# The last expert's last three output projections, token tile by token tile

### Which function is being tuned?

```python
def _attn_ref(q, k, v, alpha):            # 4 batches, 8 heads, 768 steps, 48 wide
    for t in range(S):
        state = alpha[:, :, t, :, None] * state + einsum(k[:, :, t], v[:, :, t])
        y[:, :, t] = einsum(q[:, :, t], state)

def _moe_ref(x, w_gate, w1, w2):          # 3072 tokens, D 384, 8 experts of 384 tokens each, F 1024
    # tokens go to experts greedily by logit, at most 384 to each
    for e in range(E):
        out[assigned == e] = np.maximum(x[assigned == e] @ w1[e], 0.0) @ w2[e]

def _moe2_ref(x, w_gate, w_val, w_out):   # 3072 tokens, 384 -> 1536 -> 384
    g = x @ w_gate
    silu = g * (1.0 / (1.0 + np.exp(-g)))
    val = x @ w_val
    return silu * val @ w_out
```

### Which lines change?

In the last expert alone, the last three blocks (9, 10 and 11; a, b and c in the code) are handled otherwise. TensorE makes the gate and value products of block 10 and then of block 11, with no projection between them. Then the nine pieces of the three projections follow, in an order that completes token tile 0 after four pieces, tile 1 after six and tile 2 after nine. Since three gated products then live at once, that of the last block is written to x's first chunk of tiles, `x_high` and `x_low`, which the last expert no longer reads by then. The number of matmuls, copies and stores is the same.

```diff
--- before.py
+++ after.py
@@ -1709,6 +1709,12 @@
         def by_k(bank):
             return bank[:, 0:K1 * P].rearrange("p (k c) -> p k c", k=K1)
 
+        def gated_product(j, last):
+
+            if last and j == GC - 1:
+                return x_high[:, 0, :], x_low[:, 0, :]
+            return u_high[:, j % 2, :], u_low[:, j % 2, :]
+
         def sync(sp):
             def expert(p):
 
@@ -1868,7 +1874,7 @@
                     act.activation(act_out[:, j % 2, :], ps_up[j % 2][0][:, 0:CAP],
                                    ACT.Sigmoid).then_inc(sigm_ready, 1)
                     act.wait_ge(gated_ready, GC * e + j + 1)
-                    act.copy(u_high[:, j % 2, :], ps_up[j % 2][0][:, 0:CAP]).then_inc(u_high_ready, 1)
+                    act.copy(gated_product(j, last)[0], ps_up[j % 2][0][:, 0:CAP]).then_inc(u_high_ready, 1)
                     if j in AHEAD and not last:
                         split_high(e + 1, AHEAD[j])
                     for k in () if last else TURN.get(j - 1, ()):
@@ -1940,7 +1946,8 @@
                     dve.tensor_tensor(ps_up[j % 2][0][:, 0:CAP], act_out[:, j % 2, :], ps_up[j % 2][1][:, 0:CAP],
                                       ALU.mult).then_inc(gated_ready, 1)
                     dve.wait_ge(u_high_ready, n)
-                    dve.tensor_tensor(u_low[:, j % 2, :], ps_up[j % 2][0][:, 0:CAP], u_high[:, j % 2, :].bitcast(F32),
+                    high, low = gated_product(j, last)
+                    dve.tensor_tensor(low, ps_up[j % 2][0][:, 0:CAP], high.bitcast(F32),
                                       ALU.subtract).then_inc(u_low_ready, 1)
                     route(e + 1, FC + j, last)
                     for k in () if last else TURN.get(j - 1, ()):
@@ -2032,15 +2039,31 @@
                                      z_low_ready if starting else None, K1 * e + k + 1)
                     mm.then_inc(ready, 1)
 
+            def project_tile(e, j, t, last=False):
+                if t == 0:
+                    pe.wait_ge(u_high_ready, GC * e + j + 1)
+                cols = slice(t * P, (t + 1) * P)
+                high, low = gated_product(j, last)
+                mm = product(ps_acc[t][:, 0:DM], (high[:, cols], low[:, cols]),
+                             (w.gated_high[:, j, 2 * DM:3 * DM], w.gated_low[:, j, 2 * DM:3 * DM]),
+                             j == 0, j == GC - 1, "lhs", u_low_ready if t == 0 else None, GC * e + j + 1)
+                if j == GC - 1:
+                    mm.then_inc(o_ready, 1)
+
             def project(e, j):
-                pe.wait_ge(u_high_ready, GC * e + j + 1)
                 for t in range(T3):
-                    cols = slice(t * P, (t + 1) * P)
-                    mm = product(ps_acc[t][:, 0:DM], (u_high[:, j % 2, cols], u_low[:, j % 2, cols]),
-                                 (w.gated_high[:, j, 2 * DM:3 * DM], w.gated_low[:, j, 2 * DM:3 * DM]),
-                                 j == 0, j == GC - 1, "lhs", u_low_ready if t == 0 else None, GC * e + j + 1)
-                    if j == GC - 1:
-                        mm.then_inc(o_ready, 1)
+                    project_tile(e, j, t)
+
+            def end_tile_by_tile(e):
+
+                a, b, c = range(GC - 3, GC)
+                gate_and_value(e, b)
+
+                pe.wait_ge(u_high_ready, GC * e + a + 1)
+                pe.wait_ge(u_low_ready, GC * e + a + 1)
+                gate_and_value(e, c)
+                for j, t in ((a, 0), (b, 0), (a, 1), (c, 0), (b, 1), (c, 1), (a, 2), (b, 2), (c, 2)):
+                    project_tile(e, j, t, last=True)
 
             def route(p, s, last):
                 if last:
@@ -2059,7 +2082,7 @@
                     down(e, m)
                     route(e + 1, m, last)
                 gate_and_value(e, 0)
-                for j in range(GC):
+                for j in range(GC - 3 if last else GC):
                     if j + 1 < GC:
                         gate_and_value(e, j + 1)
                     project(e, j)
@@ -2071,6 +2094,8 @@
                         if k == 2:
                             pe.wait_ge(x_low_ready, K1 * e + K1 + 1)
                         turn(K1 * e + K1 + k, k, turned_in[k])
+                if last:
+                    end_tile_by_tile(e)
 
             if again:
                 pe.wait_ge(rows_moved, 48)
```

### Where does the old version spend its time?

How to read it: one execution, slowest core, us unless ns; L and a number is a source line. 1 busy time by engine, 2 the same in 40 slices (tenths; PEclk the granted TensorE clock), 3 DMA queues, 4 the chain that set the end, 5 groups by cost and what they waited for, 6 DMA issues and landing times.

```text
span 838.4 us, 16454 instructions
## 1 busy us (share of the span) xinstructions
PE 811.7 (97%) x6005; PEld 777.1 (93%) x6005; DVE 507.9 (61%) x1143; ACT 299.9 (36%) x607; POOL 242.8 (29%) x276
## 2 busy tenths in 40 slices
PE   9999994899999999999999999999999999999995
PEld 5888883699999999999999999999999999999995
DVE  9999997747554755475547554655465546542332
ACT  2566652432343234323432243233323332333221
POOL 4222211588623041304130413041405040504001
PEclk9999997799999999999999999999999999999999
DMA  8898853402300230023002300230023002300000
GB/s 296 284 319 296 289 170 116 142 1 76 104 29 0 75 104 28 1 75 103 19 9 75 103 19 9 75 103 19 9 75 103 19 9 75 103 19 10 1 1 32
DMA packets 25921, 71.18 MB, mean 85 GB/s; under 512 B 3824, under 2 KB 10480, under 8 KB 25888
## 3 DMA queue, kind: packets, MB, share of 16 engines
q1 hardware_dynamic: 19296, 56.41, 20.7%
q0 software_dynamic: 3136, 9.64, 3.5%
q10 hardware_dynamic: 3456, 4.72, 1.5%
HBM read 61.32 MB, written 9.44 MB: 84 GB/s over the span
## 4 chain that ended last, share of the span: by engine, by line
PE 80%; DVE 2%; issue 0%; DMA 0%; POOLq 0%; ACT 0%; POOL 0%; DVEq 0%; ACTq 0%
PE ps_up L1991 48%; PE ps_acc L1991 30%; PE ps_turn_again L1199 1%; PE ps_turn L1997 1%; DMA x_tok<-x_rows,slot_token 0%; PE ps_turn_again L988 0%; PE ps_turn_again L1225 0%; PE ps_up L1997 0%; DVE quick_at_row L1051 0%; PE ps_up L2084 0%; DVE quick_at_row L901 0%; PE ps_acc L2089 0%; POOLq L2123 0%; DVE x_low L1975 0%; POOL out L1786 0%
## 5 line engine op out<-in xcount | busy, mean ns | idle before, releaser
L1991 PE MATMUL ps_up<-z_high,gated_high 128*128 128x384 f32 x576 | 195.6, 340 | 0.0
L1763 POOL TENSOR_TENSOR w_low<-w_raw,w_high 128x384 fp32r<-128x384 f32 x124 | 122.4, 1014 | 243.7 <-ACT w_high L1852 243.2
L1991 PE MATMUL ps_up<-z_low,gated_high 128*128 128x384 f32 x576 | 192.6, 334 | 0.0
L1991 PE MATMUL ps_up<-z_high,gated_low 128*128 128x384 f32 x576 | 192.6, 334 | 0.0
L1991 PEld LDWEIGHTS ps_up<-z_high,gated_high 128*128 128x128 f32 x576 | 108.4, 188 | 0.0
L1991 PEld LDWEIGHTS ps_up<-z_low,gated_high 128*128 128x128 f32 x576 | 108.1, 188 | 0.2
L1991 PEld LDWEIGHTS ps_up<-z_high,gated_low 128*128 128x128 f32 x576 | 108.3, 188 | 0.0
L1936 DVE TENSOR_TENSOR act_out<-ps_up,act_out 128x384 f32<-128x384 f32 x96 | 53.4, 556 | 87.6 <-ACT act_out L1868 85.9
L1871 ACT CAST u_high<-ps_up 128x384 fp32r<-128x384 f32 x96 | 46.3, 482 | 167.9 <-DVE ps_up L1940 167.9
L1991 PE MATMUL ps_acc<-gated_high,u_high 128*128 128x384 f32 x288 | 96.9, 336 | 0.0
L1991 PE MATMUL ps_acc<-gated_high,u_low 128*128 128x384 f32 x288 | 96.5, 335 | 0.0
(11 more groups left out here) (250 smaller groups left out, 1416.7 us busy)
## 6 DMA issues: line engine op xcount, KB each, us to landing
w_raw<-in_experts SPq DMA_DIRECT2D x64, 384.0 KB, 3.1
qka_in<-in_qka SPq DMA_DIRECT2D x22, 770.5 KB, 5.8
gated_raw<-in_gated SPq DMA_DIRECT2D x12, 576.0 KB, 5.6
v_in<-in_v SPq DMA_DIRECT2D x24, 192.0 KB, 5.4
x_rows<-y_rows ACTq DMA_DIRECT2D x24, 192.0 KB, 3.5
qka_in<-in_qka SPq DMA_DIRECT2D x2, 512.0 KB, 4.6
qka_in<-in_qka SPq DMA_DIRECT2D x2, 258.5 KB, 3.5
out<-o_tok,to_rows POOLq DMA_INDIRECT x24, 2.6
```

What stands on the lines that cost most here:

```text
L1763: part = pool.tensor_tensor(w.low[:, m % RING, cols], w.raw[:, m % RING, cols], w.high[:, m % RING, cols].bitcast(F32), ALU.subtract)
L1991: mm = pe.matmul(acc, lhs[a], rhs[b], start=(first and i == 0), stop=(last and i == 2))
```

### What were the times without the change?

| | before |
|---|---|
| time, median of 3 runs | 841.02 us (840.74 to 841.29) |
| profiled execution: its own time, its span | 840.18 us, 838.4 us |
| TensorE matmuls busy | 811.7 us (97%), 6005 instructions |
| VectorE, ScalarE, GpSimd busy | 61%, 36%, 29% |
| chain that ended last: PE | 80% of the span |
| the products into ps_up and ps_acc (L1991) in that chain | 48% and 30% |
| mean granted clock of TensorE | 0.985 |

### What was expected?

TensorE was taken to bound the last expert, with copies and three GpSimd-started stores setting the end behind it. The third store moves 1.43 us earlier: 841.02 - 1.43 = 839.6 us, range 839.1 to 840.2.

### Faster or slower?

Change in run time: -0.18%.

The changed kernel takes 839.3 us (median of 20 runs, 839.05 to 839.84) against 840.85 us for the kernel before (20 runs, 840.0 to 841.36) on the same chips. The ratio is 0.9982, with a 95% interval of 0.9976 to 0.9988: 1.55 us faster.

What follows compares the result with a forecast made beforehand.

Steps and rivals of the forecast that it cites:

- What bounds the end: Last expert's end: behind TensorE's matmuls, a tail of copies and three scattered stores, GpSimd starting one each 1.28 to 1.30 us.
- Tile 0 three pieces earlier, 1.56 us: Last three projections: token tile 0 complete after four pieces instead of seven, so ready 1.56 us earlier.
- The stall that stays: TensorE, at 828.05 us before the change: the short stall for the last gated product's low part remains but doesn't grow.
- The second limit, tile 2's copy: Third store: unmoved copy's end 830.22 plus 0.81 gives 831.03 instead of 832.46, so it moves by 1.43 us.
- The size: Whole kernel: 1.43 us less, 839.6 us; chances 0.22 faster by over 0.2%, 0.75 within 0.2%, 0.03 slower.
- The way to slower: Reordered stretch: a late gated product stalls TensorE 3.2 us, giving about 842.8 us; chance of slower 0.03.

### Why was the prediction right?

- **What bounds the end.** The prediction said that behind TensorE's last matmuls a chain of one copy and three scattered stores, started one after the other by GpSimd, sets the end. That held. In the kernel before, the three stores start 1.28 to 1.30 us apart, and they still do when tile 2 comes 1.06 us later: with six extra matmuls ahead of the last three, which finish tile 2, the kernel before took 840.92 us against 840.90 without them, with an interval that excludes a loss of 1.0 us. The main cause of the gain of 1.55 us is that the change moved the start of that chain. Counted from the sigmoid of block 10, which lies ahead of the change, the first store started at 9.79 us and now starts at 8.23 us, and the third at 12.37 and now at 10.96 us.

- **Tile 0 three pieces earlier, 1.56 us.** The prediction took this from the 0.52 us of a piece, the three matmuls of one block for one token tile. The first copy moved from 8.50 to 6.94 us behind the same sigmoid, by exactly that. It needed both halves of the change. With the products moved ahead but the pieces block by block, the first copy came at 8.37 us and the kernel took 840.56 us: its interval includes no change, and its fastest run, 839.91 us, was slower than any run of the changed kernel. With the pieces interleaved for the last two blocks but the products in the old order, TensorE waited 0.73 us for block 11's gated product, the first copy stayed at 8.50 us, and the kernel took 840.71 us against 840.90. The reason lies in both limits on tile 0: it must have its pieces, and the last of them must have block 11's gated product. Moving that block's products ahead of block 9's projection brings the product 1.56 us earlier, and the tile order lets tile 0 use it at once. From the start of block 11's sigmoid to the end of its low part it takes 3.23 us (823.49 to 826.72), and TensorE fills this with the nine matmuls of the value product, three pieces of blocks 9 and 10 and the two matmuls that need the high part alone. Since block 9's pieces for tile 2 come only after that, three gated products are alive at once, and the third needs a pair of tiles of its own.

- **The stall that stays.** The prediction left TensorE 0.17 us of waiting for the low part of block 11's gated product, as before, and 0.17 us is what the changed kernel shows.

- **The second limit, tile 2's copy.** The prediction said that the gain would not be the full 1.56 us, because tile 2's copy does not move and its store starts 0.81 us after the copy's end. The third store does start 0.81 us after the copy's end, 831.33 against 830.52 in the profile of the changed kernel, though that profile doesn't name the copy as what it waited for, and the measured shift of the store is 1.41 us where 1.43 was predicted. Two changes of tile 2's work show this limit from both sides. Six extra matmuls ahead of tile 2's last piece moved the changed kernel's third store by their full 1.04 us and took that kernel from 839.30 to 840.39 us, though they were free in the kernel before. With two of tile 2's three last pieces left out, the changed kernel took 839.31 us against 839.30; tile 2's copy came 1.07 us earlier but the third store only 0.16 us, stopped by GpSimd's spacing of 1.27 us. So the changed kernel stands where the two limits nearly meet.

- **The size.** The predicted time was 839.6 us with a gain of 1.43 us; the measured one was 839.3 us with a gain of 1.55 us, of which the interval leaves 1.0 to 2.0 us. Part of the 0.3 us between the times is that the kernel before measured 840.85 us in the larger set of runs and not 841.02. The 0.12 us between the gains is within what the runs can tell. The prediction also let everything behind the third store follow unchanged; the medians agree with that, but single profiles don't settle it, as that last stretch took 5.94 us in the one before and 6.17 us in the one after. The prediction gave 0.75 to a time within 0.2% and 0.22 to faster by more; the ratio of 0.9982 is 0.18%, so it fell just inside. The interval of 0.9976 to 0.9988 lies on both sides of that line, and which side the result fell on says little.

- **The way to slower.** A stall of 3.2 us in TensorE for want of projections between the products was given as the strongest way to lose. No stall came between the two pairs of products: the sigmoid of block 11 followed that of block 10 by 3.12 us, which is 18 matmuls at the steady pace of 0.17 us. Behind the products the only wait of TensorE was the 0.17 us named above, because the matmuls in between cover all but that of the 3.23 us that block 11's gated product takes.

### What carries over to other kernels?

When several outputs leave through one queue that starts them one by one, as here, the end is set by the later of two things: the first output plus the queue's spacing, and the last output's own path. Finishing an output earlier pays until the two meet, here at 1.41 us of 1.56, and not beyond. To finish the first output early, its last input must be made early too: neither the order of the consumers nor that of the producers alone gave a gain that the runs can show. A cheap way to find which limit holds is to pad one path and see whether the time moves: 1.04 us of extra matmuls was free before the change, and after it they put the third store 1.04 us later and the median 1.09 us higher.

### What did the runs show of the hardware?

In the last expert GpSimd's stores of a 128-row tile are shown with 0.97 to 1.00 us each. Where the data are ready there are 0.30 us of idle time between two of them, so they start 1.27 to 1.30 us apart in all seven kernels; only the third store of the changed kernel (1.43 us) and of its padded form (2.47 us) came later, held by tile 2's copy. A store that waits for its copy starts 0.81 to 0.82 us after that copy's end. What the spacing itself consists of was not tested. In the kernel before, these three stores land 3.3 to 3.7 us after their issue. The three stores of the expert before it, each of which that kernel starts only after the previous one has landed, take 2.6 us each: the three that are in flight together landed later than those alone. The Trainium skill (Perfetto Trace Analysis, DMA Instruction — SWDGE (GPSIMD)) says that such an instruction's shown end is the moment when the last descriptor has been generated, and not when the data have moved. The trace agrees that the data move later, with 1.00 us shown against 2.6 us at least to landing; when the descriptors are ready it doesn't show.

What had not been expected is how much the end of a single profile varies. From the start of the third store to the end of the span it took 5.94 us in the kernel before, 6.17 in the changed kernel and 5.24 with the pieces block by block, though the instructions of that part are the same in all three. What makes the difference stays open. The changed kernel's profile shows a span shorter by only 0.9 us (838.4 to 837.5) where the medians differ by 1.55 us. It also reached a landmark ahead of the change, ScalarE's sigmoid of block 10, 0.28 us later (820.37 against 820.09). Differences of a microsecond are to be read from a landmark within the trace and from medians, not from two spans.
